# One ScalarE exponential per attention block, with VectorE subtracting the maxima and summing the rows

### What is the reference?

```python
# q, k, v: (B=4, H=8, S=576, D=64) float32; stride 32
scores = scale * np.matmul(q, k.transpose(0, 1, 3, 2))
mask_local = (rel >= 0) & (rel < stride)                       # heads 0-3
mask_strided = (rel >= 0) & (pos_k % stride == pos_q % stride) # heads 4-7
scores = np.where(masks, scores, -1e9)
scores = scores - np.max(scores, axis=-1, keepdims=True)
attn = np.exp(scores)
attn = attn / (np.sum(attn, axis=-1, keepdims=True) + 1e-09)
attn_out = np.matmul(attn, v)
# then: relu(xk @ w_k)**2 @ w_v, times sigmoid(xr @ w_r)          (512 -> 1024 -> 512)
# then: h = relu(x @ w_in); (h * sigmoid(conv3(h))) @ w_out       (512 -> 1024 -> 512)
```

### What does the change do?

The exponentials of a block become one ScalarE operation over all its tiles, without a bias and without a second output. Ahead of it VectorE subtracts each tile's maximum from its scores, in place of scaling the maxima by -SCALE. Behind it VectorE sums each tile's exponentials with one reduction. The strided block's exponentials are no longer split over two slots.

```diff
         @block.scalar
-            def exps(h, i, part=None):
+            def exps(h, i):
                 n, w = block_at(h, i), width(h, i)
                 r = n % RING
-                wait(act, negmax, n + 1)
-                tiles = range(blocks(h)[i][2])
-                for a in tiles if part is None else tiles[SET_S * part:SET_S * part + SET_S]:
-                    e = sm[:, r, w * a:w * (a + 1)]
-                    nc.scalar.activation(e, e, ACT.Exp, bias=nb[:, r, a:a + 1], scale=SCALE,
-                                         accum_out=den[:, r, a:a + 1]).then_inc(exped, 1)
+                wait(act, lowered, n + 1)
+                e = sm[:, r, 0:w * blocks(h)[i][2]]
+                nc.scalar.activation(e, e, ACT.Exp, scale=SCALE).then_inc(exped, 1)
 
             def attention(h, slot):
-
                 for i in of_slot(h, 1, slot):
-                    exps(h, i, 0 if blocks(h)[i][0] == STR else None)
-                for i in of_slot(h, 1, slot - 1):
-                    if blocks(h)[i][0] == STR:
-                        exps(h, i, 1)
+                    exps(h, i)
...
         mask_and_max, behind the maxima of all tiles:
-                nc.vector.tensor_scalar(nb[:, r, 0:tiles], mx[:, r, 0:tiles], -SCALE, None, ALU.mult)\
-                  .then_inc(negmax, 1)
+                e = sm[:, r, 0:w * tiles].rearrange("p (a k) -> p a k", a=tiles)
+                nc.vector.tensor_tensor(e, e, mx[:, r, 0:tiles].unsqueeze(2).to_broadcast([P, tiles, w]),
+                                        ALU.subtract).then_inc(lowered, 1)
...
         normalize:
-                wait(dve, exped, tiles_at(h, i + 1))
+                wait(dve, exped, n + 1)
+                e = sm[:, r, 0:w * tiles].rearrange("p (a k) -> p a k", a=tiles)
+                nc.vector.tensor_reduce(den[:, r, 0:tiles], e, mybir.AxisListType.X, ALU.add).then_inc(summed, 1)
+                wait(dve, summed, n + 1)
                 nc.vector.tensor_scalar(den1[:, r, 0:tiles], den[:, r, 0:tiles], 1e-9, None, ALU.add)\
                   .then_inc(den_up, 1)
```

More of the change, by code:

```diff
@@ L162, in attention_channel_mix_gated_conv @@
             pt = sb("pt", [P, 2, WIDE], stack=att)
-            mx, nb, den, den1, rden = (
-                sb(n, [P, RING, TILES_S], stack=att) for n in ("mx", "nb", "den", "den1", "rden"))
+            mx, den, den1, rden = (
+                sb(n, [P, RING, TILES_S], stack=att) for n in ("mx", "den", "den1", "rden"))
         with ExitStack() as gate:
@@ L203, in attention_channel_mix_gated_conv @@
         turned = sem("turned")
-        s_done, maxed, negmax = sem("s_done"), sem("maxed"), sem("negmax")
-        exped, den_up, den_inv, normed = sem("exped"), sem("den_up"), sem("den_inv"), sem("normed")
+        s_done, maxed, lowered = sem("s_done"), sem("maxed"), sem("lowered")
+        exped, summed, den_up, den_inv, normed = sem("exped"), sem("summed"), sem("den_up"), sem("den_inv"), sem("normed")
         p_turned = sem("p_turned")
@@ L1064, in normalize @@
                 wait(dve, den_inv, n + 1)
-                e = sm[:, r, 0:w * tiles].rearrange("p (a k) -> p a k", a=tiles)
                 nc.vector.tensor_tensor(e, e, rden[:, r, 0:tiles].unsqueeze(2).to_broadcast([P, tiles, w]),
```

### Where does the old version spend its time?

One profiled execution on the slowest core, in us unless ns is written; L12 is line 12 of the kernel. 1 busy time (PEld: TensorE's weight loads), 2 busy tenths in 40 slices (PEclk: granted clock), 3 DMA queues, 4 the chain that ended last, 5 costly groups with the idle time before them and its releaser, 6 DMA issues.

```text
span 525.0 us, 15350 instructions
## 1 busy us (share of the span) xinstructions
PE 516.4 (98%) x6202; PEld 478.9 (91%) x6202; DVE 322.9 (62%) x812; ACT 287.5 (55%) x783; POOL 114.6 (22%) x139
## 2 busy tenths in 40 slices
PE   8799999999999999999999999999999999999997
PEld 6578999999999999999999999988998899889985
DVE  5769986657657566657644745881497039707910
ACT  4389288296394592690880815751583057416720
POOL 8039972031021040140221791000000000000000
PEclk9999999999999999999999999999999999999999
DMA  9893323334243342341106136001301130010011
GB/s 194 204 278 56 72 78 62 64 91 66 68 92 62 91 69 47 82 68 41 49 2 252 45 88 210 2 0 61 110 1 32 49 110 0 35 46 0 0 40 60
DMA packets 98772, 39.07 MB, mean 74 GB/s; under 512 B 91156, under 2 KB 91284, under 8 KB 98708
## 3 DMA queue, kind: packets, MB, share of 16 engines
q1 hardware_dynamic: 94334, 33.16, 25.6%
q0 software_dynamic: 1632, 4.36, 2.5%
q10 hardware_dynamic: 2742, 0.66, 0.8%
HBM read 28.72 MB, written 9.44 MB: 73 GB/s over the span
## 4 chain that ended last, share of the span: by engine, by line
PE 98%; DVE 1%; issue 0%; ACT 0%; POOL 0%; DVEq 0%; POOLq 0%
PE ps L805 19%; PE ps L815 19%; PE ps L697 9%; PE ps L698 9%; PE ps L699 8%; PE ps L748 7%; PE ps L749 7%; PE ps L750 6%; PE ps L683 5%; PE ps L560 3%; PE ps L622 2%; PE ps L603 2%; PE ps L756 1%; PE ps L672 0%; PE ps L657 0%
## 5 line engine op out<-in xcount | busy, mean ns | idle before, releaser
L496 POOL TENSOR_TENSOR k_lo<-k,k_hi 128x288 fp32r<-128x288 f32 x64 | 59.4, 932 | 192.6 <-ACT k_hi L877 192.5
L1292 DVE SCALAR_TENSOR_TENSOR cbuf<-hbuf,cols_c,cbuf 128x576 f32<-128x576 f32 x64 | 52.4, 818 | 63.5 <-ACT cbuf L982 62.4
L748 PE MATMUL ps<-k_hi,wb_hi 128*128 128x288 f32 x256 | 76.1, 297 | 0.0
L749 PE MATMUL ps<-k_lo,wb_hi 128*128 128x288 f32 x256 | 75.5, 295 | 0.0
L750 PE MATMUL ps<-k_hi,wb_lo 128*128 128x288 f32 x256 | 75.5, 295 | 0.0
L697 PE MATMUL ps<-xk_hi,wa_hi 128*128 128x288 f32 x224 | 67.0, 299 | 0.0
L698 PE MATMUL ps<-xk_lo,wa_hi 128*128 128x288 f32 x224 | 66.1, 295 | 0.0
L699 PE MATMUL ps<-xk_hi,wa_lo 128*128 128x288 f32 x224 | 66.1, 295 | 0.0
L815 PE MATMUL ps<-wb_hi,g_hi 128*128 128x512 f32 x144 | 57.5, 399 | 0.0
L815 PE MATMUL ps<-wb_hi,g_lo 128*128 128x512 f32 x144 | 56.7, 394 | 0.0
L815 PE MATMUL ps<-wb_lo,g_hi 128*128 128x512 f32 x144 | 56.5, 392 | 0.0
(11 more groups left out here) (112 smaller groups left out, 1160.3 us busy)
## 6 DMA issues: line engine op xcount, KB each, us to landing
x2d<-x2s SPq DMA_DIRECT2D x8, 576.0 KB, 3.1
x2raw<-x2d SPq DMA_DIRECT2D x4, 1152.0 KB, 5.8
out_dram<-ob SPq DMA_DIRECT2D x16, 256.0 KB, 2.0
raw<-in_q_dram SPq DMA_DIRECT2D x96, 36.0 KB, 1.9
raw<-in_k_dram SPq DMA_DIRECT2D x96, 36.0 KB, 1.9
wk_raw<-in_moe_w_k_dram SPq DMA_DIRECT2D x4, 512.0 KB, 9.4
wv_raw<-in_moe_w_v_dram SPq DMA_DIRECT2D x4, 512.0 KB, 5.1
ws<-in_moe_w_in_dram POOLq DMA_DIRECT2D x4, 512.0 KB, 7.3
```

What stands on the lines that cost most here:

```text
L496: nc.gpsimd.tensor_tensor(k2_lo[:, m], k2[:, m % K2RING], k2_hi[:, m].bitcast(F32), ALU.subtract).then_inc(k2_done, 1)
L748: nc.tensor.matmul(dst, wb_hi[:, f, cols], k2_hi[:, f, :], start=(f == 0), stop=False)
L749: nc.tensor.matmul(dst, wb_hi[:, f, cols], k2_lo[:, f, :], start=False, stop=False)
L1292: nc.vector.scalar_tensor_tensor(out=c, in0=h[:, o:o + S], scalar=conv[:, o, m:m + 1], in1=c, op0=ALU.mult, op1=ALU.add).then_inc(conv_ste ...
```

### How long did it take before?

| what | before |
|---|---|
| time, median of 3 runs | 528.0 us (527.39 to 528.87) |
| span of the profiled execution | 525.0 us |
| PE busy | 516.4 us (98%) |
| DVE busy | 322.9 us (62%) |
| ACT busy | 287.5 us (55%) |
| POOL busy | 114.6 us (22%) |
| granted TensorE clock | 9 tenths or more in all 40 slices |

### What was predicted before the run?

TensorE was taken to bound the kernel, with VectorE on the path at the start; 0.4 to 1.5 us there and 0 to 0.5 in half 0 gave 0.4 to 2.0, likeliest 0.7 over 528.0: 528.7 us, range 526.8 to 530.6.

### What happened to the run time?

New time over old: 1.0023, so close to no change.

| | before | after |
|---|---|---|
| time, median (22 runs each) | 527.85 us (527.09 to 529.49) | 529.27 us (527.89 to 530.37) |
| ratio after / before | | 1.0023, 95% interval 1.0014 to 1.0031 |
| span of the profiled execution | 525.0 us | 527.6 us |
| PE busy | 516.4 us | 520.1 us |
| DVE busy | 322.9 us | 336.4 us |

The kernel became slower by 0.23%, some 1.2 us (the medians are 1.4 us apart; 1.2 us is the ratio's figure). The profiled execution of before, 525.0 us, was a quick one (the same kernel's second profile has 526.1 us), so the spans' difference of 2.6 us overstates it. ScalarE lost 39.4 us of busy time and nothing came of it.

A forecast was written before the change was run, and what follows sets the result against it.

The forecast's parts named there:

- TensorE bounds the later halves, so ScalarE's time buys nothing: Halves 0 and next: TensorE busy 28.98 of 29 us and all 38 us, so ScalarE's some 40 us less buys nothing.
- A subtraction or a reduction costs what the multiplication of the block costs: VectorE, 17 blocks: each added operation costs about the same block's multiplication, 0.53 us at 352 elements; estimate 0.4 to 1.2 us.
- The sum of about 20 us more: VectorE, whole kernel: a subtraction and a reduction in each of 17 blocks, less the small scaling that goes.
- Half 0's tight place: Strided transpose, 1.15 us ahead of its matmuls: about 3 us added against 2 us of waiting gone, costing 0 to 0.5 us.
- The start: 1.5 us of VectorE's delay, of which 1.14 may be given back: Ahead of the first product: about 1.5 us added; idle time before the strided values may return 1.14, leaving 0.4 us.
- the forecast chain: At the start TensorE waits for VectorE's transposed block before the local values and for the mixed input before the first product.

The follow-up runs named there:

- reordered start: Half 0 with the old exponentials but its first block normalised ahead of the third block's maxima, halves 1 to 7 as after the change: 527.86 us, ratio 1.0004.

### Why was the prediction right in size and wrong on the mechanism at the start?

**The main cause.** The change makes the start slower, and no loss is seen in the rest. With the new form in half 0 alone the kernel took a ratio of 1.0017 (1.0004 to 1.0031); with the old form there and the new one in halves 1 to 7, 1.0000 (0.9984 to 1.0017) in the repeat, and 0.9972 and, with a reordered start, 1.0004 in the others. Most of the loss goes by the length of TensorE's half clock at the start (1.2 GHz instead of 2.4), which the mean clock of each execution tells: in the profiles it lasts 3.4 us (one stretch), 6.8 us (two) or isn't there. With the new start 25 of 46 executions had two stretches of half clock, 19 one, 2 none; the kernel before had two in 3 of 116, one in 38, none in 75 (its 22 runs of the first comparison have no clock on record). Within one kernel two stretches cost 1.3 to 1.8 us over one: 529.75 against 528.39 us in the first comparison, 530.19 against 528.38 in its repeat, 529.78 against 528.53 with the new form in half 0 alone. In the profile this is the first eight products, 3.28 us instead of 2.18. In 25 of 46 executions that makes 0.7 to 1.0 us in the mean, an estimate, of the 1.2 us. And where the changed kernel, with nine more idle matmuls ahead of the first values, kept full clock in 12 of 13 executions, its ratio was 0.9998 (0.9986 to 1.0009). The rest is not placed: at one stretch too the new start took 528.38 and 528.53 us, against 527.93 and 528.06 us of the unchanged kernel beside it.

**TensorE bounds the later halves, so ScalarE's time buys nothing.** Right. ScalarE's busy time fell by 39.4 us (about 40 was forecast); TensorE's way from the start's end to the gated convolution took 293.14 and 293.64 us in two profiles after, 293.22 and 292.95 before. Over all profiles the medians are 293.64 us with the new later halves and 293.28 with the old, within the spread of either. In one profile of a kernel with the old form there, TensorE did wait 1.4 us for ScalarE's relu; in the medians this doesn't show.

**A subtraction or a reduction costs what the multiplication of the block costs.** Right: 12.8 us in 17 subtractions, 11.6 us in 17 reductions, 12.7 us in 17 multiplications. The Trainium skill ("VectorE: DVE Perf Modes", the perf-mode tier table) gives float32 tensor_tensor and tensor_reduce the same 1x mode; the trace doesn't show modes, but 755 and 682 ns for one fit that. The sum of about 20 us more was right for the operations themselves: 24.4 us of new ones less the 5.5 us of scalings that went is 18.9. VectorE's busy time rose by only 13.5 us, because its mixing operations, which the change doesn't touch, became shorter: the 32 differences took 16.3 us instead of 19.0 and the two groups of 28 mixes 15.9 and 13.6 instead of 19.9 and 14.8, and the second profile of either kernel repeats it within 0.1 us. Why is not shown. TensorE bounds those stretches, so it bought no time.

**Half 0's tight place.** The forecast was 0 to 0.5 us where four more VectorE operations run under half 0's products. Right: the slack of the strided transpose ahead of its readers fell from 1.15 to 0.24 us and no wait came.

**The start: 1.5 us of VectorE's delay, of which 1.14 may be given back.** The forecast was 528.7 us, within 0.3% of the time before; measured were 529.27 us and a rise of 1.2 us. The size lies within the 0.4 to 1.5 us of this term, but that is in good part luck: the time came from a half clock that the sum doesn't have. The sum took TensorE to wait for VectorE ahead of the first local values. TensorE has a gap there between two idle matmuls that wait for nobody: 0.98 us in the unchanged kernel's first profile (short), 2.63 us in its second (long). With a short gap and full clock the forecast chain holds. With the reduction alone changed, in such an execution, the first product came 0.96 us later (7.81 us behind the transpose of the constants instead of 6.85), the idle 1.14 us ahead of the strided values were gone, and half 0's first turning of rows came no later (14.17 us behind it instead of 14.41). Delay and giving back are as forecast, the giving back in full. But no profile of the whole change is of that kind; the five with its start have the long gap (2.08 to 2.36 us). Nor does VectorE end the long gap. In the unchanged kernel's second profile the two transposed blocks were ready at 15.5 and 16.7 us, and TensorE went on at 16.55, with an idle matmul that needs neither. In the changed kernel with the first block normalised 2 us sooner TensorE still went on at 16.30. And with nine more idle matmuls ahead of the values, which wait for nobody, the gap came between the same two idle matmuls. So what ends it is neither VectorE nor a wait that the program states. The likeliest is the arrival of TensorE's own instructions. In the kernel before's first profile a packet of instructions lands in the stretch 10.7 to 12.3 us, two lines of that stretch's queues:

```profile
q1 hardware_dynamic: 114, 0.43, 89.2%
q8 instruction: 1, 0.02, 5.8%
```

The changed kernel has none there, and one in 13.5 to 14.8 us:

```profile
q1 hardware_dynamic: 87, 0.33, 82.0%
q0 software_dynamic: 76, 0.03, 11.2%
q8 instruction: 1, 0.02, 5.3%
```

In the profiles at the long gap this packet landed at 14.0 to 14.95 us and TensorE went on 1.4 to 1.7 us later (in the unchanged kernel's second profile at 14.95 and 16.55). At the short gap it landed at 11.8 to 12.3 us and TensorE went on 1.6 to 1.9 us later. The five profiles with the packet that early are the five without half clock; the nine others have it. That TensorE waits for the packet is inferred from this, not shown; no run changed it alone. The load queue q1 took 82 to 89% of the DMA engines' time beside it. A long gap hides VectorE's delay: the first product began 8.63 us behind the transpose of the constants in the unchanged kernel and 8.68 us in the changed one, both with the long gap. It is 6.85 us where the gap was the short one.

So the delay did not add up along the chain, as the sum had it. It changed what TensorE does while its clock is at half. The unchanged kernel's profile is back at 2.4 GHz by the first product (2.18 us for eight); in both profiles of the changed one the second block's transpose ended at 18.1 and 18.4 us instead of 16.7, the first values stretched to 2.82 us from 2.29, or waited 0.34 us, and the clock was still at half over the product (3.28 and 3.40 us). Over all profiles the first values took 2.29 to 2.56 us in the five with one stretch where they ran at half clock, and 2.82 to 2.96 us, waits included, in the three with two. The Trainium skill ("TensorE: Matmul & The Clock Gate", What's actually happening) says that "activity releases the throttle"; the runs agree in that nine more idle matmuls in the changed kernel brought 12 of 13 executions to full clock. That the stretched values are what keeps the clock down fits all profiles, but no run changed that alone.

**Not settled.** Delaying VectorE by 1.00 us in the kernel before gave 1.0007 (0.9993 to 1.0021) and two stretches in only 1 of 12. VectorE's subtraction alone gave 0.9997 (0.9982 to 1.0011) with two stretches in none of 12, the reduction alone 1.0000 (0.9986 to 1.0014) with two in 4 of 12. Only with both, and ScalarE's single operation, is a loss clear of noise; one of 0.1% isn't excluded in the others, and no run has both without the single operation. Starting the first block's normalisation about 2 us sooner in the changed kernel brought full clock back in 4 of 12 executions and yet a ratio of 1.0016 (1.0001 to 1.0031). So how much delay, and at which of the two transposes, tips the clock is open, and effects of 0.1% are at the limit of 12 executions each. Open too is what one stretch costs: with fewer idle matmuls in the unchanged kernel, all 12 executions so, the ratio was 1.0003 (0.9988 to 1.0018), but within single kernels its median lay between 0.5 us below and 1.5 us above that of full clock.

**No version beat both kernels.** The best candidates, with half 0 as before and the later halves changed, can't be told from the kernel before.

### What carries over to other kernels?

When one engine is busy for the whole of a stage, taking work off another engine there is worth nothing (here a seventh of ScalarE's busy time), and the price of the change is read at the one place where the engines take turns, here the first 25 us. There, a delay may be hidden, given back, or change the clock, and differently from one execution to the next: look first whether the gap is ended by the engine that seems late (compare the time of its last instruction with the restart), and then at the granted clock behind the gap. One profile isn't enough for effects below 1%: two of the same kernel differed by 1.1 us in span, and a ratio of 0.9972 with an interval clear of 1 became 1.0000 in a repeat.

### What did the runs show of the hardware?

- The first 3.4 us of half clock, behind an idle gap, cost less than the 1.7 us that half of them would be: with one such stretch in all 12 executions the ratio was 1.0003 (0.9988 to 1.0018), at most 1 us. Within other kernels such executions had medians up to 1.5 us above those of full clock. The second stretch, over large matmuls, cost 1.1 to 1.9 us in the six sets of runs with at least three executions of either kind.
- The same program's TensorE gap lasted 0.98 us in one execution and 2.63 us in another, and the profile gives both as "issue", a wait for nothing that it shows.
- The reading of ScalarE's second output was 187 ns for each of 160 tiles, 30.0 us in all, over a third of the exponentials' ScalarE time of 82.2 us. One operation over a block of four to eleven tiles took 639 ns in the mean, less than two single tiles with their readings (2 x 515 ns).
- VectorE's mixing operations of 128x288 took less time when the later halves had the new form: 569 or 570 ns in place of 708 or 709 for one group of 28, 507 to 510 in place of 595 to 597 for the 32 differences, in every profile with the whole new form there (with one part of it the means lie between). The cause isn't shown.
